# Query and key rows read dims by tokens, with the preparation items of the attention stage placed anew

## What was changed

q and k arrive in the launch already laid out as (head and dim) by token, so one DMA for each brings a pair's 128x768 tile, and the T items are gone. High parts of q and k are copies from SBUF by ScalarE, low parts are subtractions from SBUF by VectorE (for the first pair by GpSimd). The projection of the first pair is one float32 matmul an item in place of three float32r ones. The low parts of v are made by VectorE and not GpSimd, in another step. The remaining items are spread anew over the steps: J one a step, M three a step, and the last four M and the second MT of a pair are left to the first two steps of the pair itself. The order of DMA issues on the sync queue changes, and 28 in place of 38 filler matmuls stand at the start.

```diff
-_T = [("T", 0, x, h) for x in "qk" for h in (0, 1)]
+_X = [(x, h) for x in "qk" for h in (0, 1)]
 _J = [("J", 0, x, h) for x in "qk" for h in (0, 1)]
 _M = [("M", a, i, h) for a in (0, 1) for i in range(KT) for h in (0, 1)]
 _MT = [("MT", a, 0, 0) for a in (0, 1)]
-STEP_ITEMS = [_T[0:2], _T[2:4], _J[0:2], _J[2:4], _M[0:3], _M[3:6], _M[6:9], _M[9:12],
-              _M[12:14] + _MT[0:1] + _M[14:15], _M[15:18], _M[18:21], _M[21:24]]
-ITEMS = sum(STEP_ITEMS, []) + _MT[1:2]
+STEP_ITEMS = [[], _J[0:1], _J[1:2], _J[2:3], _J[3:4], _M[0:3], _M[3:6], _M[6:9], _M[9:12],
+              _M[12:13] + _MT[0:1] + _M[13:14], _M[14:17], _M[17:20]]
+LEFT_ITEMS = [_M[20:23], _M[23:24] + _MT[1:2]]
+ITEMS = sum(STEP_ITEMS + LEFT_ITEMS, [])
 NI = len(ITEMS)
 AT = {item: idx for idx, item in enumerate(ITEMS)}
 _ENDS = np.cumsum([0] + [len(x) for x in STEP_ITEMS])
 TODO = [range(int(a), int(b)) for a, b in zip(_ENDS[:-1], _ENDS[1:])]
-
-
-FIRST_ITEMS = _T + [_J[0], _J[2], _J[3], _J[1]] + _M[:2 * KT] + _MT[0:1] + _M[2 * KT:] + _MT[1:2]
+LEFT = int(_ENDS[-1])
+LEFT_TODO = [range(LEFT, LEFT + len(LEFT_ITEMS[0])), range(LEFT + len(LEFT_ITEMS[0]), NI)]
+
+
+FIRST_ITEMS = _J + _M[:2 * KT] + _MT[0:1] + _M[2 * KT:] + _MT[1:2]
 AHEAD = FIRST_ITEMS.index(_MT[0]) + 1
 FIRST_AT = {item: idx for idx, item in enumerate(FIRST_ITEMS)}
 _SPLIT = 4
 _FIRST = [(0, i) for i in range(AHEAD, NI)]
-_SECOND = [(1, i) for i in range(NI - 1)]
+_SECOND = [(1, i) for i in range(LEFT)]
+_CUTS = [0, 2, 4, 8, 12, 16, 19, 22, LEFT]
 FIRST_TODO = ([_FIRST[len(_FIRST) * s // _SPLIT:len(_FIRST) * (s + 1) // _SPLIT] for s in range(_SPLIT)]
-              + [_SECOND[len(_SECOND) * s // (STEPS - _SPLIT):len(_SECOND) * (s + 1) // (STEPS - _SPLIT)]
-                 for s in range(STEPS - _SPLIT)])
+              + [_SECOND[a:b] for a, b in zip(_CUTS[:-1], _CUTS[1:])])
 def item_of(p, idx):
...
-PLACES = [(5, 5), (4, 4), (2, 4), (0, 2), (0, 3, 9), (3, 4, 8), (1, 4, 7), (0, 3, 4),
-          (0, 3, 8, 9), (2, 4, 7), (0, 4, 7), (0, 2, 6)]
-LEFT_PLACE = 3
-NTI = len(_T)
-VALUES_AT = 6
+PLACES = [(), (8,), (4,), (4,), (4,), (1, 4, 7), (1, 4, 7), (1, 4, 7), (1, 4, 7),
+          (1, 4, 7), (1, 4, 7), (1, 4, 7)]
+LEFT_PLACES = [(1, 4, 7), (0, 6)]
+NX = len(_X)
+HIGH_AT = (0, 2)
+FIRST_HIGH_AT = (2, 3)
+VALUES_AT = 3
+FIRST_VALUES_AT = 6
 LAG = 2
 RING = 3
 SC = S // P
...
-        raw_q = sb("raw_q", [P, KT, 2, D], F32, am)
-        raw_k = sb("raw_k", [P, KT, 2, D], F32, am)
+        raw_q = sb("raw_q", [P, S], F32, am)
+        raw_k = sb("raw_k", [P, S], F32, am)
...
-                for raw, rows, signal in ((raw_q, q_t, s[0]), (raw_k, k_t, s[1])):
-                    for a in (0, 1):
-                        sp.dma_start(raw[:, :, a, :], rows[:, bass.ds(head + a, 1), :].rearrange("p o (j d) -> p (o j) d", d=D)).then_inc(signal, 16)
+                for raw, rows, signal in ((raw_q, q, s[0]), (raw_k, k, s[1])):
+                    sp.dma_start(raw[:], rows[bass.ds(head * D, P), :]).then_inc(signal, 16)
...
-                sp.wait_ge(work_free, NI * p + NTI)
+                sp.wait_ge(lo_ready, NX * p + NX)
...
                     load_next_v(p, u, next_hp)
+                    gather_sums(p - 1)
                 lay_shift(p, u, 1)
                 spread_features(p + 1, 1 - u)
-                if not first:
-                    gather_sums(p - 1)
-                spread_query_masks(p + 1, 1 - u)
-                spread_key_masks(p + 1, 1 - u)
                 if not first:
                     store_inverse(p - 1)
                 spread_parts(p + 1, 1 - u, 0)
                 if not first:
                     spread_inverse(p - 1)
+                spread_query_masks(p + 1, 1 - u)
                 spread_parts(p + 1, 1 - u, 1)
-                lay_shift(p + 1, 1 - u, 0)
+                spread_key_masks(p + 1, 1 - u)
                 if after_hp is not None:
                     load_qk(pair_heads(after_hp, u))
...
-            sp.wait_ge(first_in[1], 32)
+            sp.wait_ge(first_in[1], 16)
             load_v(0)
-            sp.wait_ge(hi_ready, NTI)
+            sp.wait_ge(hi_ready, NX)
             for dst, below, j in ((q_hh[0][0], 0, 0), (q_hh[0][0], 1, 0), (k_hl[0][0], 0, 1)):
                 part_to(sp, dst, below, hi_rows, j, 0, score_in[0])
-            sp.wait_ge(work_free, NTI)
+            sp.wait_ge(lo_ready, NX)
             part_to(sp, q_lm[0][0], 0, lo_rows, 0, 0, score_in[0])
             part_to(sp, k_hl[0][0], 1, lo_rows, 1, 0, score_in[0])
             sp.dma_start(cst[:, C_EARLY:C_N], const[:, C_EARLY:C_N]).then_inc(rest_in, 16)
+            sp.wait_ge(work_free, FIRST_AT[_J[3]] + 1)
+            sp.wait_ge(own_features, NX)
             load_qk(pair_heads(0, 1))
             load_next_v(0, 0, 0)
             sp.dma_start(wgs[:, :, 0:E], moe2_w_gate.rearrange("(c p) e -> p c e", p=P)).then_inc(wgs_in, 16)
...
-                if turns > 2 and kind == "J":
-                    pe.wait_ge(work_free, at(p, "T", 0, x, h) + 1)
-                if turns > 2 and kind == "M" and (x, h) == (0, 0):
-                    pe.wait_ge(work_free, at(p, "J", 0, "k", 1) + 1)
-                if turns > 2 and kind == "M" and (x, h) == (KT // 2, 0):
-                    pe.wait_ge(work_free, at(p, "J", 0, "q", 1) + 1)
+                if turns > 2 and kind == "M" and x == 0:
+                    pe.wait_ge(work_free, at(p, "J", 0, "k", h) + 1)
                 cols = slice(h * HALF, (h + 1) * HALF)
-                if kind == "T":
-                    if isinstance(p, int) and p == 0:
-                        if h == 0:
-                            pe.wait_ge(first_in["qk".index(x)], 32)
-                    elif idx == 0:
-                        pe.wait_ge(qk_in, 64 * p)
+                if kind == "J" and isinstance(p, int) and p == 0:
+                    if h == 0:
+                        pe.wait_ge(first_in["qk".index(x)], 16)
                     raw = raw_q if x == "q" else raw_k
-                    for j in range(3):
-                        rows = raw[:, 3 * h + j].rearrange("p a d -> p (a d)")
-                        last = pe.transpose(bank[:, j * P:(j + 1) * P], rows, ident)
+                    last = pe.matmul(bank[:, 0:HALF], proj_f[:, "qk".index(x), :], raw[:, cols], start=True, stop=True)
                 elif kind == "J":
                     j = "qk".index(x)
                     o = bank[:, 0:HALF]
+                    pe.wait_ge(lo_ready, NX * p + _X.index((x, h)) + 1)
                     pe.matmul(o, proj_hi[:, j, :], hi_rows[:, j, cols], start=True, stop=False)
                     pe.matmul(o, proj_lo[:, j, :], hi_rows[:, j, cols], start=False, stop=False)
                     last = pe.matmul(o, proj_hi[:, j, :], lo_rows[:, j, cols], start=False, stop=True)
                 elif kind == "M":
                     if x == 0 and h == 0:
                         if isinstance(p, int) and (p, a) == (0, 0):
-                            pe.wait_ge(own_features, NTI)
+                            pe.wait_ge(own_features, NX)
                         else:
...
-                        todo = [(0, NI - 1)] if s == 0 else []
-                        places = [LEFT_PLACE] if s == 0 else []
+                        todo = [(0, idx) for idx in LEFT_TODO[s]] if s < len(LEFT_TODO) else []
+                        places = list(LEFT_PLACES[s]) if s < len(LEFT_TODO) else []
...
-            stay_busy(38)
+            stay_busy(28)
             pe.wait_ge(const_in, 16)
             for idx in range(AHEAD):
                 kind, _, x, h = FIRST_ITEMS[idx]
                 if idx == FIRST_AT[_J[0]]:
-                    pe.wait_ge(proj_ready, 1)
+                    pe.wait_ge(proj_chain, 5)
                 if idx == FIRST_AT[_M[0]]:
...
-            def split_high(p, idx):
-
-                _, _, x, h = item_of(p, idx)
-                if idx == 0 and not (isinstance(p, int) and p == 0):
+            def split_high(p, x):
+
+                if x == "q" and not (isinstance(p, int) and p == 0):
+                    act.wait_ge(qk_in, 32 * p)
                     for a in (0, 1):
                         act.wait_ge(feature_in[a], 32 * p)
                         act.wait_ge(score_in[a], 80 * p)
-                act.wait_ge(work_full, NI * p + idx + 1)
-                act.copy(hi_rows[:, "qk".index(x), h * HALF:(h + 1) * HALF],
-                         work_banks(p, idx)[0][:, 0:HALF]).then_inc(hi_ready, 1)
+                raw = raw_q if x == "q" else raw_k
+                for h in (0, 1):
+                    cols = slice(h * HALF, (h + 1) * HALF)
+                    act.copy(hi_rows[:, "qk".index(x), cols], raw[:, cols]).then_inc(hi_ready, 1)
...
-                    for ahead, idx in FIRST_TODO[s] if first else [] if last else [(1, idx) for idx in TODO[s]]:
-                        if item_of(p + ahead, idx)[0] == "T":
-                            split_high(p + ahead, idx)
+                    high_at = FIRST_HIGH_AT if first else HIGH_AT
```

(87 more changed lines are left out.)

## The program it belongs to

```python
def attn(q, k, v, proj):                       # q, k, v: (2, 8, 768, 64), proj: (64, 6)
    q_bits = einsum('bhsd,dk->bhsk', q, proj) > 0       # k_bits likewise
    q_bucket = sum(q_bits * 2 ** arange(6))             # k_bucket likewise
    mask = q_bucket[:, :, :, None] == k_bucket[:, :, None, :]
    scores = where(mask, q @ k.T / sqrt(64), -1e9)
    attn = exp(scores - max(scores)); attn /= sum(attn) + 1e-9
    return attn @ v

x = attn(...).transpose(0, 2, 1, 3).reshape(1536, 512)
h = x @ w_in; x = (h * sigmoid(h)) @ w_out     # 512 -> 2048 -> 512
# then a second expert layer: skip score, gate over 8 experts, w1 (512x1024), relu, w2 (1024x512)
```

## Where the time went without the edit

| | |
|---|---|
| median of 3 runs | 648.35 us |
| profiled execution: time / span | 646.26 us / 644.4 us |
| busy over the span | PE 627.0, VectorE 409.2, ScalarE 392.1, GpSimd 369.4 us |
| 63 to 97 us (steady attention): PE / VectorE / ScalarE / GpSimd busy of 34.00 us | 34.00 (196 matmuls) / 24.69 / 25.52 / 30.03 us |
| 298 to 450 us (dense layer): PE busy | 152.00 of 152.00 us |
| PE clock granted, 20 to 30 us / 30 to 450 us | 0.66 / 1.00 of full speed |
| DMA share, 63 to 231 us | 0.73 to 0.82 |

### Its profile

The page is one execution under the profiler, slowest core; times in us unless marked ns, Lnnn a source line. Parts: engine busy times, 40 slices in busy tenths (PEclk is TensorE's granted clock), DMA queues, the critical chain, the costliest instruction groups (busy, mean ns, idle before and its releaser), DMA issues.

```text
span 644.4 us, 10822 instructions
## 1 busy us (share of the span) xinstructions
PE 627.0 (97%) x3307; PEld 554.2 (86%) x3307; DVE 409.2 (64%) x739; ACT 392.1 (61%) x602; POOL 369.4 (57%) x260
## 2 busy tenths in 40 slices
PE   8899999999999998999999999999999989999996
PEld 6789999999999988888888888888878879889885
DVE  6687768686777777343335777336777347777682
ACT  3466777777778779454445665446656354767761
POOL 3467889898989864365555444554445643322221
PEclk9799999999999999999999999999999999999999
DMA  7876778695969752254355544463535575999810
GB/s 172 147 159 163 160 178 186 151 230 130 233 136 200 165 133 76 51 168 130 114 139 155 163 127 164 133 218 125 161 117 149 197 242 165 398 397 399 289 55 26
DMA packets 98076, 111.18 MB, mean 173 GB/s; under 512 B 36849, under 2 KB 63819, under 8 KB 98044
## 3 DMA queue, kind: packets, MB, share of 16 engines
q1 hardware_dynamic: 95522, 106.12, 58.8%
q0 software_dynamic: 1600, 3.10, 1.3%
q10 hardware_dynamic: 922, 1.57, 1.2%
HBM read 76.58 MB, written 13.45 MB: 140 GB/s over the span
## 4 chain that ended last, share of the span: by engine, by line
PE 59%; issue 20%; POOL 12%; DVE 3%; DMA 3%; ACT 1%; SPq 1%; POOLq 1%; DVEq 0%; ACTq 0%
PE value_ps L739 14%; POOL wo_lo L1701 7%; PE bank L953 7%; PE work_ps L695 6%; PE score_ps L721 5%; PE score_ps L716 5%; POOL wi_lo L1697 4%; PE bank L991 4%; PE bank L813 3%; PE bank L964 3%; PE work_ps L680 2%; PE bank L941 1%; PE bank L822 1%; PE bank L824 1%; PE bank L823 1%
## 5 line engine op out<-in xcount | busy, mean ns | idle before, releaser
L1668 POOL TENSOR_TENSOR probs_lo<-probs,probs_hi 128x772 fp32r<-128x772 f32 x84 | 159.7, 1904 | 36.0 <-ACT probs L1068 35.9
L1701 POOL TENSOR_TENSOR wo_lo<-raw_rows,wo_hi 128x512 fp32r<-128x512 f32 x48 | 62.2, 1296 | 89.5 <-ACT wo_hi L1136 89.3
L1326 DVE TENSOR_REDUCE half_max<-work_ps 128x1 f32<-128x384 f32 x180 | 96.4, 553 | 23.3 <-PE work_ps L695 18.1
L1066 ACT ACTIVATE probs_hi<-score_ps 128x768 fp32r<-128x768 f32 x96 | 78.4, 817 | 52.8 <-PE score_ps L721 52.2
L1429 DVE TENSOR_TENSOR gf<-bank,sig 128x512 f32<-128x512 f32 x48 | 33.2, 692 | 100.3 <-ACT sig L1148 100.3
L1697 POOL TENSOR_TENSOR wi_lo<-raw_rows,wi_hi 128x512 fp32r<-128x512 f32 x48 | 71.1, 1481 | 43.3 <-ACT wi_hi L1089 41.3
L1148 ACT ACTIVATE sig<-bank 128x512 f32<-128x512 f32 x48 | 28.7, 598 | 104.2 <-PE bank L813 104.2
L1068 ACT ACTIVATE probs<-score_ps 128x768 f32<-128x768 f32 x96 | 77.8, 810 | 0.0
L822 PE MATMUL bank<-wo_hi,g_hi 128*128 128x512 f32 x188 | 73.1, 389 | 0.0
L823 PE MATMUL bank<-wo_lo,g_hi 128*128 128x512 f32 x188 | 73.1, 389 | 0.0
L824 PE MATMUL bank<-wo_hi,g_lo 128*128 128x512 f32 x188 | 73.1, 389 | 0.0
(11 more groups left out here) (202 smaller groups left out, 1323.6 us busy)
## 6 DMA issues: line engine op xcount, KB each, us to landing
w_raw<-in_moe_w SPq DMA_DIRECT2D x8, 2048.0 KB, 13.8
raw_rows<-in_moe_w_in SPq DMA_DIRECT2D x48, 256.0 KB, 2.8
raw_rows<-in_moe_w_out SPq DMA_DIRECT2D x48, 256.0 KB, 2.6
w_raw<-in_moe_w SPq DMA_DIRECT2D x16, 512.0 KB, 3.7
w_more<-in_moe_w SPq DMA_DIRECT2D x4, 2048.0 KB, 13.9
q_hh<-hi_rows SPq DMA_DIRECT2D x30, 192.0 KB, 3.5
expert_rows<-pad_rows SPq DMA_DIRECT2D x19, 257.0 KB, 5.1
raw_q<-in_q SPq DMA_DIRECT2D x16, 192.0 KB, 3.5
```

The lines of the kernel that those rows point to most:

```text
L1326: dve.tensor_reduce(half_max[a][:, x, h:h + 1], ps, AX.X, ALU.max).then_inc(work_free, 1)
L1668: pool.tensor_tensor(probs_lo[s % RING][:], probs[s % 2][:], probs_hi[s % RING][:].bitcast(F32), ALU.subtract).then_inc(probs_ready, 1)
L1701: pool.tensor_tensor(wo_lo[:, s, :], raw_out[:, s, :], wo_hi[:, s, :].bitcast(F32), ALU.subtract).then_inc(wo_ready, 1)
```

## A guess before measuring

The prediction took TensorE to bound the attention stage and the dense layer: 648.35 us less 11 (9.2 for transposes, about 2 at the start), plus up to 1 given back at the start, for 638.5 us, range 634 to 643.5.

## Measured

The kernel takes 714.27 us after the change (median of 4 runs, 712.10 to 722.42) against 648.59 us before on the same chip: the ratio is 1.104, with a 95% interval of 1.097 to 1.110. The profiled execution took 712.1 us. It is 66 us slower, where 638.5 us were forecast.

The account below looks back on a forecast made before the run.

Parts of the forecast that it names:

- That TensorE sets the pace: Attention stage: TensorE busy 34.00 of 34.00 us between 63 and 97 us, so matmul time saved in a pair reaches the end.
- Twelve transposes a pair are worth 1.32 us, 9.2 us in all: Attention stage: six transposes cost 0.66 us, a pair's twelve 1.32; removing them for seven prepared pairs saves 9.2 us.
- The start, 2 us sooner: First pair: without transposes, with fewer loads and one matmul per projection, the masks' matmuls start about 2 us sooner than 10.85.
- the evener steps: Attention stage: may remove a few tenths of a pair's waits for work_ps, taken as equal to about 1 us of new waiting.
- GpSimd's four low parts, priced at up to 1 us: Start: GpSimd makes q's and k's four low parts, 1.0 us each, possibly delaying the first scores; gives back up to 1 us.
- GpSimd will not become the limit: Attention stage: losing v's low parts takes 2.0 us of GpSimd's load, so it does not limit at 28.4 us a pair.
- VectorE's new work in the first two steps costs 0.2 us a pair: Steps 0 and 1: second MT waits for the row maximum behind q's low parts; 0.2 us a pair, about 1 in all.
- the sum: Whole kernel: 648.35 us less 11 us, plus 1 us, gives 638.5 us.
- The strongest way to the other side: VectorE late in steps 0 and 1, ScalarE behind exponentials: TensorE waits 1.8 us a pair, 12.6 in all; about 650; slower 0.04.

## Review

### Why the prediction was wrong

The main cause of the 66 us are two kinds of new waits of TensorE, in each of the seven prepared pairs of heads, and neither comes from the removed transposes. One is for the copy of the key masks to the second head, which the change issues behind ten other loads: with it alone moved ahead of the last five of those, the kernel took 678.0 us and not 714.3. The other is for VectorE's subtraction that makes the low parts of q, k and v, from two SBUF inputs, while GpSimd works: with the copy early and those instructions replaced by equally large ones with one SBUF input (so the low parts of q, k and v are zero from the second pair on), the kernel took 656.4 us. Together that is 58 of 66 us. TensorE's idle time grew by 51.1 us, and its busy time, with 110 fewer matmuls, by 14.7 us.

**That TensorE sets the pace: right.** It was busy 34.00 of 34.00 us in the stage before. It is also why every microsecond in which it waits now is lost.

**Twelve transposes a pair are worth 1.32 us, 9.2 us in all: seen in part.** The transposes are gone from the trace, but no run went below the kernel before. With both causes out TensorE was busy 621.2 us, against 627.0 before, 5.8 less, which fits a part of the 9.2; but it was idle 14.8 us more. The gain was never measured by itself. Nor did the evener steps take waits away: the kernel before had 3 us of them in the whole stage, so there was hardly anything to take.

**The start, 2 us sooner: wrong in sign.** The masks' matmuls began 1.6 us later. The float32 projections start at 6.57 us, once VectorE has the projection ready, and the masks that VectorE makes from them follow each other 1.28 us apart (8.23, 9.51, 10.79, 12.07 us), where the three float32r matmuls that one replaces took 0.53 us. The loads of q and k did land earlier, the constants did not: they are now issued second on their queue, and VectorE, which waits for them, starts on the projection at 5.71 us, against 4.46 before. GpSimd's four low parts, priced at up to 1 us, were done at 12.69 us, ahead of the row maxima.

**GpSimd will not become the limit: right, and beside the point.** Its busy time fell from 369.4 to 361.9 us. The prediction asked only how much work each engine has; what mattered was what two engines do at the same time.

**VectorE's new work in the first two steps costs 0.2 us a pair: this is the step that failed.** The place was right: the second MT item waits for the row maximum behind q's low parts. The size was not (nor is 0.2 us a pair quite the 1 us of the sum: over seven pairs it is 1.4). I took an SBUF subtraction to last as long as the one from PSUM, 0.56 us. It took up to 2.2 us in the changed kernel. TensorE waited 13.2 us for the row maximum behind q's low parts, and 9.4 us in the fifth step for reductions behind v's, for which the sum had no term. Another 4.6 us it waited behind xf, the scaling of the pair before, which also has two SBUF inputs and whose median rose from 0.86 to 1.85 us. With v's low parts alone moved to VectorE, the kernel before went from 648.1 to 667.1 us; with an instruction of the same size and one SBUF input in their place, to 659.9. So of those 19 us about 7 go with the second input and 12 with the place in a dense step, whatever xf loses beside GpSimd there included.

**The order of the DMA issues was not in the sum at all.** The sum put this term at nothing, without a reason. The diff has the key masks' copy behind the loads of both heads' parts; the last five of these took the queue 3.6 us (0.6 to 0.9 us for an issue in the trace), and the reader comes at a fixed step. 23.1 us of TensorE's waits are for this copy.

**The strongest way to the other side named 1.8 us of waits a pair and 650 us.** It had VectorE in steps 0 and 1 right and the rest wrong: the waits are 7.6 us a pair (53 us over seven), no wait of TensorE for ScalarE is among them, and it had nothing for the clock. Around each of the long copy waits TensorE ran at half clock for some microseconds (starts 0.32 us apart and not 0.18; behind one of them that cost 1.4 us); the stage's granted clock fell from 1.00 to 0.91, which is about 48 us at half clock. TensorE idled in some 7 of these, so they cost about 20 us. Roughly, 50 us of added waits and 20 for the clock, less 9 for the transposes, come to 61 of the 66 measured. These shares are estimates from the rows, not measured one by one.

The Trainium skill, page SBUF — State Buffer, section "Who interferes with whom", says that a VectorE instruction with two SBUF inputs contends with a GpSimd instruction that reads SBUF, that the port pair which they share is an exclusive lock, so that the order of issue decides who is blocked, and that `tensor_reduce` never contends. The traces agree: 537 to 2229 ns for the two-input subtraction of 384 elements, 529 to 556 ns for the reduction of the same size, and 546 to 559 ns for the subtraction with one input in PSUM. In one place GpSimd was the one that lost time: one of its instructions took 2.90 us in place of 1.9 while two subtractions of VectorE, begun 0.18 us behind it, took their 1.00.

**What stays open.** 6 to 8 us above the kernel before (655.4 and 656.4 against 649.1 and 648.1) are left with both causes out. Three orders of the sync queue gave 655.4, 656.4 and 660.5 us, each with another wait in its place (the inverse, the copy and the shift row, the sums), so none of them brings it. In the fastest of the three, 8.7 us of TensorE's waits stand behind xf, at 1.2 to 2.1 us in place of 0.6. It kept its two SBUF inputs in every run, so what it costs was not tested. The items' new places may be another part, but the old places with the new layout were not tried.

### What to carry to other kernels

When a subtraction moves from PSUM to SBUF, or from one engine to another, its length can no longer be read from the old rows: with two SBUF inputs on VectorE, ask what GpSimd runs at that moment, and ask it again of instructions that the change only shifts in time. When a diff reorders a queue, count the issues that now stand ahead of each transfer that somebody waits for at a fixed place. TensorE, where it is the bottleneck, can pay for a stall again in lower clock, and two causes that stall it in one loop hide each other, so remove both before judging either.

### What the runs showed of the hardware that was not expected

- A subtraction of 384 float32 elements a partition on VectorE takes 0.55 us alone and up to 2.8 us beside GpSimd's of 772 elements (1.9 us each) when both its inputs are in SBUF; two in a row took 4.9 us in one pair, with v's low parts back on GpSimd.
- GpSimd hardly pays for it: the mean of its own instruction is 1.906 us in the changed kernel, 1.904 before and 1.868 with one SBUF input for the low parts; a single one took 2.90 us.
- An unchanged VectorE instruction with two SBUF inputs, xf, went from a median of 0.86 to 1.85 us in the changed kernel, and to 0.61 in the kernel with both causes out.
- From 1.4 us after a wait of 3.0 us TensorE ran for 3.2 us with starts 0.32 us apart in place of 0.18, at a granted clock of 0.66 over 5 us. Of sixteen waits of 1.0 to 2.3 us, four had such a stretch in them or right behind them.
- A float32 matmul of 384 columns took 1.28 us from one projection to the next, against 0.53 us for three float32r ones, both at a granted clock of 1.00.
